# Attention and two expert layers: another order of attention units, sums of v in halves, and gate logits in four column tiles

## The chip, the cores and the metric

One core of a Trainium2 chip runs the whole program. The metric is the device time in microseconds (us) of one launch. In a profile, PE is TensorE (PEld its weight loads), DVE is VectorE, ACT is ScalarE, POOL is GpSimd and SP is the engine whose queue issues most of the DMAs.

## The reference

The input is q, k, v of shape (4, 8, 576, 64): four batches, eight heads, 576 tokens, all float32. Three things are computed, one behind the other:

```python
# attention, for each batch and head
q_d, k_d, v_d = mean over groups of 4 tokens of q, k, v      # 144 pooled tokens
out_d = softmax(q_d @ k_d.T / 8) @ v_d                       # "pooled" attention
local = softmax(where(|i - j| < 4, q @ k.T / 8, -1e9)) @ v   # "local" attention, a band of 7
x = repeat(out_d, 4) + local                                 # 2304 tokens x 512
# two mixture-of-experts layers, 8 experts, 512 -> 1024 -> 512
logits = x @ w_gate;  e = argmax(logits);  g = softmax(logits)[e]
y = relu(x @ w1[e]) @ w2[e] * g      # the first layer also times sigmoid((x @ w_output_gate)[e])
```

## The kernel before, in words

**Two parts.** The first part (0 to about 156 us) is the attention. The second is the two expert layers: tokens are sorted by expert, gathered in tiles of 128 rows, and multiplied by weights split into a high and a low part. Only the first part, its loads and the weights' first loads behind it are touched here.

**Units and slots.** Attention is cut into 34 units. A pooled unit `pBJ` is one pair of heads J of batch B over all 144 pooled tokens. A local unit `lI` is 128 consecutive tokens, all heads. Class `Order` (line 66) holds a list of their names, and every engine runs a loop over "slots" with it. In slot k, TensorE does the scores of unit k (`scores`, L980 pooled, L997 local), the gate logits of the local unit at place k-6 (`gate_logits`, L1056), the transposes of the probabilities of unit k-3 (`turn_probs`, L1009 pooled, L1015 local), the transposes of the rows of the local unit k-5 (`rows`, L1048), and the product with v of unit k-4 (`times_v`, L1028 pooled, L1038 local). VectorE in slot k does the maxima of unit k (`maxima`, L685 and L686, or L691 and L694), the sums of unit k-1 (`sums`, L703), the addition of pooled and local output for unit k-4 (`add_pooled`, L713), and the pooling of k and q for the pooled unit k+2 (`pool_pair`, L664 and L667). GpSimd subtracts the maxima of local unit k (`shift`, L383), normalises unit k-1 (`normalise`, L390 or L394), and in some slots adds up v over groups of four tokens (`sum_v`, L405 and L408). ScalarE does the exponentials (L521, L524) and copies out of PSUM (`probs_out` L493 and L496, `rows_out` L509, `logits_out` L515, `pooled_out` L502).

Every engine works through its own list in order, so a wait in one slot holds everything that stands behind it on that engine.

**v sums.** The four rows of each group of v lie in one buffer, `v4`, which is shared by all batches. Batch 0 is summed on VectorE in slot 2 with three additions of 72x1024 (`sum_first_v`, L674 to L676). Batches 1, 2 and 3 are summed on GpSimd, one addition of 72x1024 in each of three slots (4 to 6, 11 to 13, 19 to 21). The sync queue loads the next batch into `v4` when the sum of the one before is complete, and it loads the q and k of the batch after next right behind it.

**Loads.** The sync queue starts q and k of batch 0 pair by pair, then v4 of batch 0, two windows of v, q and k of batch 1 as a whole, two more windows, and then it waits for the first sum of v before it goes on. `kT` has 582 columns for each batch and pair.

**Gate logits.** For each local unit the transposed rows `xT` (four blocks of 128x128) are the fixed operand and the 16 gate columns the moving one: four products accumulate in one place of PSUM bank 7, the bank that also takes the transposes of `rows`. So `rows` of the next local unit waits until the logits are copied out (`l_copy`). A float32 product shows as two records in the profile (x8 in a row of L1056 is four products), a transpose as one.

Of the kernel before, what the change touches and what calls it, by code (L numbers as in the profile page):

```python
# [10 lines left out]
ALU = mybir.AluOpType  # L11
# [3 lines left out]
P = 128  # L15
# [22 lines left out]
SP_ROWS = S + 2 * BAND  # L38
WINDOWS, OUTS = 4, 3
# [26 lines left out]
class Order:  # L66


    def __init__(self):
        names = ("p00 p01 p02 p03 l0 p10 l1 p11 l2 p12 l3 p13 l4 p20 l5 p21 l6 p22 l7 p23 l8 "  # L70
# [4 lines left out]
        self.v_steps = {}  # L75
# [13 lines left out]
def attention_moe(nc, q_cols, k_cols, v_rows, w_gates1, moe_w1, moe_w2, w_gate2, w_gate2_t, moe2_w1, moe2_w2, out):  # L89
    ctx = ExitStack()  # L90
    with ctx:
# [59 lines left out]
        wg1 = sb_early("wg1", [P, KD, 2 * E])  # L151
# [3 lines left out]
        kT = sb_early("kT", [P, HP, B * SP_ROWS])  # L155
# [22 lines left out]
        def sb_routing(name, shape, dt=F32):  # L178
# [32 lines left out]
         l_mm, l_copy, cleared, counted, ident_done, band_done) = [sem(n) for n in (  # L211
             "consts tok_table wg_in v4_in pooled v_part v_pooled scored s_read shifted_in "
             "s_exp s_inv s_norm bank_full bank_read pv out_read x_ev x_tr x_copy "
             "l_mm l_copy cleared counted ident_done band_done").split()]
# [16 lines left out]
        qk_first = [sem(f"qk_first{pair}") for pair in range(HP)]  # L231
        qk_in = [None] + [sem(f"qk_in{b}") for b in range(1, B)]
# [8 lines left out]


# [28 lines left out]
        def _(sp):  # L271
            def load_qk(b, pairs, done):
                for cols, dram, rows in ((kT, k_cols, SP_ROWS), (qT, q_cols, S)):
                    sp.dma_start(cols[:, pairs, b * rows:(b + 1) * rows],
                                 dram[:, pairs, b * rows:(b + 1) * rows]).then_inc(done, 16)
# [16 lines left out]

            load_qk(0, slice(0, 1), qk_first[0])
            load_qk(0, slice(1, 2), qk_first[1])
            load_qk(0, slice(2, 3), qk_first[2])
            load_qk(0, slice(3, 4), qk_first[3])
            load_v4(0)
            load_windows(0)
            load_windows(1)
            load_qk(1, slice(0, HP), qk_in[1])  # L300
            load_windows(2)
            load_windows(3)
            for slot in order.slots:
                if slot == 2:
                    load_v4(1)
                    load_qk(2, slice(0, HP), qk_in[2])
                if slot in order.v_steps:
                    b, f = order.v_steps[slot]
                    if f == FACTOR - 1 and b + 1 < B:
                        load_v4(b + 1)  # L310
                        if b + 2 < B:
                            load_qk(b + 2, slice(0, HP), qk_in[b + 2])
# [10 lines left out]
            for layer, (w1, w2) in enumerate(((moe_w1, moe_w2), (moe2_w1, moe2_w2))):  # L323
# [14 lines left out]
                if layer == 0:  # L338
                    sp.wait_ge(v_pooled, B)
# [12 lines left out]
        def _(pool):  # L352
# [19 lines left out]
            g.memset(ones[:, :], 1.0).then_inc(tok_table, 1)  # L372
            g.memset(logits[:, :, :], 0.0).then_inc(tok_table, 1)
# [24 lines left out]
            def sum_v(b, f):  # L398

                total, part = v_sum[:, b % 2, :, :], v4[:, :, f, :]  # L400
                if f == 1:
# [3 lines left out]
                    g.tensor_tensor(total, v4[:, :, 0, :], part, ALU.add).then_inc(v_part, 1)  # L405
                else:
                    pool.wait_ge(v_part, (b - 1) * (FACTOR - 2) + f - 1)
                    g.tensor_tensor(total, total, part, ALU.add).then_inc(v_part if f < FACTOR - 1 else v_pooled, 1)  # L408

            for k in order.slots:  # L410
# [4 lines left out]
                if k in order.v_steps:  # L415
                    sum_v(*order.v_steps[k])
# [66 lines left out]
        def _(act):  # L483
            a = nc.scalar
            act.dma_start(wg1[:, :, :], w_gates1.rearrange("(k p) e -> p k e", p=P)).then_inc(wg_in, 16)
# [26 lines left out]

            def logits_out(i):
                act.wait_ge(l_mm, i + 1)
# [729 lines left out]
```

## Time and profile before

| what | value |
|---|---|
| runs, median (lowest to highest) | 782.36 us (780.44 to 783.4) |
| the profiled execution's own time | 783.84 us |
| its span, first to last instruction | 782.1 us |
| PE busy, share of the span | 727.1 us, 93% |
| DVE busy | 495.5 us, 63% |
| ACT busy | 332.4 us, 42% |
| POOL busy | 190.1 us, 24% |
| mean granted TensorE clock | 0.966 of full speed |
| DMA, mean over the span | 151 GB/s |
| first slices of the span, DMA | 252 to 265 GB/s until about 39 us |

The times of the span are counted from its first instruction. Most of the span belongs to the expert layers, where PE is busy nearly without a pause. The attention's last instruction is a copy of gate logits that starts at 155.64 us. "Idle before" in a row is the time in which the engine did nothing ahead of that instruction, with what ended it.

### The profile page before, as it was taken

What the parts mean: (1) busy time and instruction counts of PE and PEld (TensorE: products, weight loads), DVE (VectorE), ACT (ScalarE), POOL (GpSimd) and SP (SyncE); (2) the same over time, 40 slices, a digit from 0 to 9 for tenths busy, and PEclk for the clock granted to TensorE, in tenths of its full rate; (3) what the DMA queues carried; (4) which work ended last, traced back from release to release, by engine and by line L of the source; (5) the groups of instructions that cost most, each with busy time, mean ns of one, the idle gap of its engine ahead of it and who ended that gap; (6) DMA issues with size and microseconds to landing.
All of it is one profiled execution on the core that took longest, in us unless ns stands there. A gap on an engine that the chain in (4) does not pass through costs nothing.

```text
span 782.1 us, 15472 instructions
## 1 busy us (share of the span) xinstructions
PE 727.1 (93%) x4867; PEld 598.7 (77%) x4868; DVE 495.5 (63%) x942; ACT 332.4 (42%) x430; POOL 190.1 (24%) x238
## 2 busy tenths in 40 slices
PE   3598999989999999999999989999999999999993
PEld 2377888877888878888778768688888888888882
DVE  8768899289669888889897857613444513646100
ACT  2245456345246444455535350124445524646221
POOL 3378567010111111211111001011222211222111
PEclk9998899889999999999999988899999999999997
DMA  9966322849617544366462602511625624461100
GB/s 252 265 193 171 98 100 87 290 142 362 234 40 221 182 147 158 137 186 229 160 230 93 202 28 61 195 42 63 230 87 205 206 86 141 170 220 40 54 27 17
DMA packets 46582, 118.26 MB, mean 151 GB/s; under 512 B 5943, under 2 KB 5943, under 8 KB 45840
## 3 DMA queue, kind: packets, MB, share of 16 engines
q1 hardware_dynamic: 35552, 88.32, 34.7%
q0 software_dynamic: 7200, 22.55, 8.4%
q10 hardware_dynamic: 3792, 6.87, 2.4%
q8 instruction: 25, 0.41, 0.2%
q14 instruction: 13, 0.11, 0.0%
HBM read 100.68 MB, written 18.09 MB: 152 GB/s over the span
## 4 chain that ended last, share of the span: by engine, by line
PE 63%; DVE 16%; issue 9%; POOL 5%; DVEq 2%; ACT 2%; DMA 2%; POOLq 0%; ACTq 0%; SPq 0%
PE psum L1160 16%; PE psum L1132 15%; PE psum L1138 8%; PE psum L1165 8%; PE psum L1147 4%; DVE w_lo L741 3%; DVE psum L899 2%; PE psum L1118 2%; DMA staged<-in_v_rows 2%; PE psum L1063 2%; PE psum L1056 2%; DVE l_now L899 1%; PE psum L1180 1%; PE psum L1015 1%; DVE hid_lo L888 1%
## 5 line engine op out<-in xcount | busy, mean ns | idle before, releaser
L741 DVE TENSOR_TENSOR w_lo<-staged,w_hi 128x1024 f32 (+1 forms) x128 | 148.0, 1219 | 25.7 <-issue 23.0
L1160 PE MATMUL psum<-w_hi,hid_hi 128*128 128x512 f32 x352 | 141.6, 402 | 4.5 <-ACT hid_hi L595 2.9
L1132 PE MATMUL psum<-w_hi,x_hi 128*128 128x512 f32 x352 | 142.9, 406 | 1.6 <-ACT x_hi L574 1.6
L888 DVE TENSOR_TENSOR hid_lo<-psum,hid_hi 128x1024 fp32r<-128x1024 f32 x44 | 53.7, 1220 | 141.2 <-ACT hid_hi L595 141.2
L1132 PE MATMUL psum<-w_lo,x_hi 128*128 128x512 f32 x352 | 140.3, 399 | 0.0
L1160 PE MATMUL psum<-w_lo,hid_hi 128*128 128x512 f32 x352 | 137.9, 392 | 0.0
L545 ACT ACTIVATE w_hi<-staged 128x1024 f32 (+1 forms) x128 | 124.7, 1048 | 4.1 <-issue 3.7
L568 ACT ACTIVATE y_sb<-psum,gate_list 128x512 f32<-128x512 f32 x44 | 30.3, 690 | 203.3 <-PE psum L1165 200.2
L899 DVE CUSTOM_DVE_ANT_0 psum<-y_sb,wg 128x512 f32<-128x512 f32 x168 | 109.8, 723 | 0.0
L1138 PE MATMUL psum<-w_hi,x_lo 128*128 128x512 f32 x352 | 90.0, 398 | 3.3 <-DVE x_lo L882 3.3
L588 ACT ACTIVATE hid<-psum 128x1024 f32<-128x1024 f32 x44 | 45.2, 1027 | 99.6 <-PE psum L1138 99.6
L1165 PE MATMUL psum<-w_hi,hid_lo 128*128 128x512 f32 x352 | 87.1, 389 | 0.0
L1138 PEld LDWEIGHTS psum<-w_hi,x_lo 128*128 128x128 f32 x352 | 65.7, 188 | 21.4 <-DVE x_lo L882 5.9
L1160 PEld LDWEIGHTS psum<-w_hi,hid_hi 128*128 128x128 f32 x352 | 66.2, 188 | 18.6 <-issue 5.6
L1132 PEld LDWEIGHTS psum<-w_hi,x_hi 128*128 128x128 f32 x352 | 66.7, 190 | 15.4 <-DVE w_lo L741 2.0
L1132 PEld LDWEIGHTS psum<-w_lo,x_hi 128*128 128x128 f32 x352 | 66.8, 190 | 14.8
L1165 PEld LDWEIGHTS psum<-w_hi,hid_lo 128*128 128x128 f32 x352 | 66.1, 188 | 13.7
L1160 PEld LDWEIGHTS psum<-w_lo,hid_hi 128*128 128x128 f32 x352 | 66.2, 188 | 13.1
L882 DVE TENSOR_TENSOR x_lo<-psum,x_hi 128x512 fp32r<-128x512 f32 x44 | 30.2, 687 | 49.1 <-ACT x_hi L574 39.8
L459 POOL DMA_INDIRECT out<-y_sb,dst_now x22 | 22.6, 1029 | 116.6 <-ACT y_sb L568 116.6
L1147 PE MATMUL psum<-ident,hid 128*128 128x128 f32 x352 | 47.3, 279 | 0.0
L442 POOL DMA_INDIRECT x_in<-x_rows,src_now x19 | 23.3, 1226 | 98.6 <-PE psum L1118 98.6
(173 smaller groups left out, 909.7 us busy)
## 6 DMA issues: line engine op xcount, KB each, us to landing
staged<-in_moe_w SPq DMA_DIRECT2D x128, 512.0 KB, 5.4
y_rows<-y_sb POOLq DMA_DIRECT2D x22, 256.0 KB, 4.6
v_win<-in_v_rows SPq DMA_DIRECT2D x36, 140.0 KB
staged<-in_v_rows SPq DMA_DIRECT2D x8, 576.0 KB
x_rows<-x_out ACTq DMA_DIRECT2D x18, 256.0 KB, 2.1
kT<-in_k_cols SPq DMA_DIRECT2D x3, 1164.0 KB, 15.4
qT<-in_q_cols SPq DMA_DIRECT2D x3, 1152.0 KB, 19.0
wg<-in_w_gate_t ACTq DMA_DIRECT2D x1, 2048.0 KB, 11.1
```

The lines of the kernel that those rows point to most:

```text
L545: a.activation(w_hi[:, bass.ds(slot + c * PIECE, PIECE)], staged[:, c * PIECE:(c + 1) * PIECE], ACT.Copy).then_inc(hi_done[half], 1)
L568: a.activation(y_sb[:, :], psum[:, 5, :], ACT.Copy, scale=gate_list[:, bass.ds(j, 1)]).then_inc(y_ev, 1)
L588: a.activation(hid[:, :].rearrange("p (c n) -> p c n", c=2), psum[:, 0:2, :], ACT.Relu).then_inc(h_ev, 1)
L741: w.tensor_tensor(w_lo[:, at], staged[:, c * PIECE:(c + 1) * PIECE], w_hi[:, at].bitcast(F32), ALU.subtract).then_inc(lo_done[half], 1)
L882: w.tensor_tensor(lo, psum[:, 4, :], hi.bitcast(F32), ALU.subtract).then_inc(x_inT_ev, 1)
L888: w.tensor_tensor(lo, psum[:, 2:4, :], hi.bitcast(F32), ALU.subtract).then_inc(hT_lo, 1)
L899: w.tensor_tensor_reduce(psum[:, 6 + e % 2, :], y_sb[:, :], wg2[:, e, :], 1.0, 0.0, ALU.mult, ALU.add, l_now[:, e:e + 1]).then_inc(l_step, 1)
L1132: m.matmul(psum[:, c, :], x_hi[:, i, :], wt[:, o:o + 512], start=(i == 0 and wt is w_hi), stop=False)
L1138: ins = m.matmul(psum[:, c, :], x_lo[:, i, :], w_hi[:, o:o + 512], start=False, stop=(i == KD - 1))
L1147: ins = m.transpose(psum[:, 2 + i // 4, (i % 4) * P:(i % 4 + 1) * P], hid[:, i * P:(i + 1) * P], ident[:, :])
L1160: m.matmul(psum[:, 5, :], hid_hi[:, i, :], wt[:, o:o + DM], start=(i == 0 and wt is w_hi), stop=False)
L1165: ins = m.matmul(psum[:, 5, :], hid_lo[:, i, :], w_hi[:, o:o + DM], start=False, stop=(i == KF - 1))
```

## The change

- The order of units is another at the start: `l0 l1 p10 l2 p11 l3 p12 p13 l4` in place of `l0 p10 l1 p11 l2 p12 l3 p13 l4`. From `l4` on it is the same.
- The sums of v are cut in halves of 72x512 (c = 0 and 1). For batch 0, VectorE does half 0 and GpSimd half 1, both in slot 3. For batch 1, GpSimd does two halves' additions in each of slots 6, 7, 8; for batches 2 and 3 one in each of slots 10 to 15 and 18 to 23. `v_pooled` now counts halves.
- Loads: q and k of all batches pair by pair, each pair with its own semaphore; the first window ahead of v4; one pair of batch 1 ahead of the third window. The second v4 waits for both halves of the first. `kT` has 592 columns for each batch and pair.
- Gate logits: the 16 gate columns, padded to 32, are the fixed operand, and the four blocks of `xT` the moving one. The four products go to four column tiles (PSUM partitions 0, 32, 64, 96), each 32x128. ScalarE copies the 128x128 result (`parts_out`), and one product with a 128x16 table of ones (`sum_rows`) adds the four parts and turns them to 128x16 (`gate_logits`, now behind `turn_probs` in the slot). `logits_out` moves behind `probs_out`. For `l13` to `l17` the logits go to bank 0 or 2 and `rows` does not wait for the copy.

```diff
-        names = ("p00 p01 p02 p03 l0 p10 l1 p11 l2 p12 l3 p13 l4 p20 l5 p21 l6 p22 l7 p23 l8 "
+        names = ("p00 p01 p02 p03 l0 l1 p10 l2 p11 l3 p12 p13 l4 p20 l5 p21 l6 p22 l7 p23 l8 "
                  "l9 p30 l10 p31 l11 p32 l12 p33 l13 l14 l15 l16 l17").split()
...
-        for b, slots in ((1, (4, 5, 6)), (2, (11, 12, 13)), (3, (19, 20, 21))):
-            for f, slot in enumerate(slots, 1):
-                self.v_steps[slot] = (b, f)
+        self.v_steps = {k: [] for k in self.slots}
+        self.v_steps[3] = [(0, 1, f) for f in range(1, FACTOR)]
+        for b, slots in ((1, (6, 6, 7, 7, 8, 8)), (2, (10, 11, 12, 13, 14, 15)), (3, (18, 19, 20, 21, 22, 23))):
+            for i, slot in enumerate(slots):
+                self.v_steps[slot].append((b, i // (FACTOR - 1), i % (FACTOR - 1) + 1))
...
+        def logits_bank(i):
+            return 2 * (i % 2) if order.place(("local", i)) + TURN + 3 >= order.n else ps_x
...
             def load_v4(b):
                 if b:
-                    sp.wait_ge(v_pooled, b)
+                    sp.wait_ge(v_pooled, 2 * b)
...
-            load_qk(0, slice(0, 1), qk_first[0])
-            load_qk(0, slice(1, 2), qk_first[1])
-            load_qk(0, slice(2, 3), qk_first[2])
-            load_qk(0, slice(3, 4), qk_first[3])
+            for pair in range(HP):
+                load_qk(0, pair)
+            load_windows(0)
             load_v4(0)
-            load_windows(0)
             load_windows(1)
-            load_qk(1, slice(0, HP), qk_in[1])
+            load_qk(1, 0)
             load_windows(2)
+            for pair in range(1, HP):
+                load_qk(1, pair)
             load_windows(3)
...
+            g.memset(sum_rows[:, :], 0.0).then_inc(selected, 1)
+            for part in range(HP):
+                pool.wait_ge(selected, part + 1)
+                g.affine_select(out=sum_rows[:, :], in_=sum_rows[:, :], compare_op=ALU.not_equal, fill=1.0, base=-32 * part,
+                                pattern=[[-1, 2 * E]], channel_multiplier=1).then_inc(selected, 1)
...
+            def parts_out(i):
+                act.wait_ge(l_mm, i + 1)
+                act.wait_ge(l_sum, i)
+                a.activation(part_logits[:, :], psum[:, logits_bank(i), 0:P], ACT.Copy).then_inc(l_part, 1)
+
             def logits_out(i):
-                act.wait_ge(l_mm, i + 1)
-                a.activation(logits[:, i, :], psum[:, ps_x, 0:2 * E], ACT.Copy).then_inc(l_copy, 1)
+                act.wait_ge(l_sum, i + 1)
+                a.activation(logits[:, i, :], psum[:, logits_bank(i), P:P + 2 * E], ACT.Copy).then_inc(l_copy, 1)
...
-                if k == 2:
+                if k == 3:
                     sum_first_v()
...
             def rows(i, k):
                 pe.wait_ge(out_read, k + 1)
-                if i:
+                if i and logits_bank(i - 1) == ps_x:
                     pe.wait_ge(l_copy, i)
...
+            def gate_parts(i):
...
+                pe.wait_ge(x_copy, i + 1)
+                if logits_bank(i) != ps_x:
+                    pe.wait_ge(s_read, order.n)
+                    pe.wait_ge(l_copy, i - 1)
                 for pair in range(HP):
-                    ins = m.matmul(psum[:, ps_x, 0:2 * E], xT[i % 3][:, pair, :], wg1[:, pair, :],
-                                   start=(pair == 0), stop=(pair == HP - 1))
+                    ins = m.matmul(psum[32 * pair:32 * (pair + 1), logits_bank(i), 0:P], wg1[:, pair, :],
+                                   xT[i % 3][:, pair, :], start=True, stop=True)
                 ins.then_inc(l_mm, 1)
+
+            def gate_logits(i):
+                pe.wait_ge(l_part, i + 1)
+                m.matmul(psum[:, logits_bank(i), P:P + 2 * E], part_logits[:, :], sum_rows[:, :],
+                         start=True, stop=True).then_inc(l_sum, 1)
```

## Rows read from the trace of the kernel before

**Rows 1.** The page's second part: granted TensorE clock in 40 slices of 19.55 us
```profile
PEclk9998899889999999999999988899999999999997
```
**Rows 2.** Timeline of DVE: start us, us, engine, line, operation, [idle before <-releaser]
```profile
18.32 2.05 DVE L675 TENSOR_TENSOR v_sum<-v_sum,staged 72x1024 f32<-72x1024 f32 x1
20.40 1.22 DVE L676 TENSOR_TENSOR v_sum<-v_sum,staged 72x1024 f32<-72x1024 f32 x1
...
26.99 0.75 DVE L664 TENSOR_REDUCE k_pool<-kT 128x144 f32<-128x576 f32 x1 [3.04 <-DMA qT<-in_q_cols]
```
**Rows 3.** Timeline of POOL
```profile
17.25 2.04 POOL L394 TENSOR_TENSOR dprob<-dprob,dsum 72x576 f32<-72x576 f32 x1 [2.47 <-DVE dsum L704]
...
36.31 2.34 POOL L405 TENSOR_TENSOR v_sum<-staged 72x1024 f32<-72x1024 f32 x1 [4.18 <-DMA staged<-in_v_rows]
...
60.71 2.36 POOL L405 TENSOR_TENSOR v_sum<-staged 72x1024 f32<-72x1024 f32 x1
...
64.12 1.14 POOL L394 TENSOR_TENSOR dprob<-dprob,dsum 72x576 f32<-72x576 f32 x1
...
68.61 2.35 POOL L408 TENSOR_TENSOR v_sum<-v_sum,staged 72x1024 f32<-72x1024 f32 x1
```
**Rows 4.** Timeline of PE, 31 to 47 us
```profile
31.98 1.21 PE L997 MATMUL psum<-kT,qT 64*64 64x70 f32 x32
...
35.39 1.24 PE L980 MATMUL psum<-k_pool,q_pool 64*72 64x144 f32 x8
39.87 1.89 PE L1015 MATMUL psum<-ident,prob 128*70 128x128 f32 x8 [3.25 <-POOL prob L390]
...
42.85 1.21 PE L997 MATMUL psum<-kT,qT 64*64 64x70 f32 x32
...
45.95 1.98 PE L1038 MATMUL psum<-turned,v_win 70*64 70x64 f32 x32
```
**Rows 5.** Timeline of DVE: the first maximum of a pooled unit in slots 11, 15, 17, 28
```profile
57.13 0.75 DVE L685 TENSOR_REDUCE dmax<-psum 72x4 f32<-72x576 f32 x1
...
70.15 0.74 DVE L685 TENSOR_REDUCE dmax<-psum 72x4 f32<-72x576 f32 x1
...
80.26 0.76 DVE L685 TENSOR_REDUCE dmax<-psum 72x4 f32<-72x576 f32 x1 [0.48 <-PE psum L980]
...
119.55 0.74 DVE L685 TENSOR_REDUCE dmax<-psum 72x4 f32<-72x576 f32 x1
```
**Rows 6.** Timeline of PE, 71 to 85 us
```profile
71.68 0.72 PE L997 MATMUL psum<-kT,qT 64*64 64x70 f32 x32
74.26 1.89 PE L1056 MATMUL psum<-wg,xT 128*128 128x16 f32 x8 [1.86 <-ACT x_out L509]
...
84.01 0.76 PE L997 MATMUL psum<-kT,qT 64*64 64x70 f32 x32
```
**Rows 7.** Timeline of PE and ACT, the last slots of the attention
```profile
146.33 1.06 PE L1056 MATMUL psum<-wg,xT 128*128 128x16 f32 x8
...
149.69 1.89 PE L1056 MATMUL psum<-wg,xT 128*128 128x16 f32 x8
...
153.72 1.89 PE L1056 MATMUL psum<-wg,xT 128*128 128x16 f32 x8 [0.69 <-ACT x_out L509]
155.64 0.18 ACT L515 ACTIVATE logits<-psum 128x16 f32<-128x16 f32 x1 [1.98 <-PE psum L1056]
```
**Rows 8.** Timeline of PE and ACT: rows that bound the new operations
```profile
59.08 0.72 PE L997 MATMUL psum<-kT,qT 64*64 64x70 f32 x32
59.73 1.07 PE L1056 MATMUL psum<-wg,xT 128*128 128x16 f32 x8
60.64 0.67 PE L1009 MATMUL psum<-ident,dprob 72*72 72x72 f32 x8
...
159.45 2.92 PE L1063 MATMUL psum<-ones,earlier 128*128 128x128 f32 x24
...
60.04 0.29 ACT L502 ACTIVATE d_out<-psum 128x144 f32<-128x144 f32 x1 [0.42 <-ACT x_out L509]
```

More of the change, by code:

```diff
@@ L230, in attention_moe @@
         lo_done = [sem("w1_lo_done"), sem("w2_lo_done")]
-        qk_first = [sem(f"qk_first{pair}") for pair in range(HP)]
-        qk_in = [None] + [sem(f"qk_in{b}") for b in range(1, B)]
+        qk_in = [[sem(f"qk_in{b}_{pair}") for pair in range(HP)] for b in range(B)]
         v_in = [sem(f"v_in{r}") for r in range(WINDOWS)]
@@ L271, in _, with load_qk @@
         def _(sp):
[L272 to L275, printed above, removed]
+            def load_qk(b, pair):
+                for cols, dram, rows in ((kT, k_cols, K_COLS), (qT, q_cols, S)):
+                    sp.dma_start(cols[:, pair, b * rows:(b + 1) * rows],
+                                 dram[:, pair, b * rows:(b + 1) * rows]).then_inc(qk_in[b][pair], 16)
             def load_v4(b):
                 if b:
-                    sp.wait_ge(v_pooled, b)
+                    sp.wait_ge(v_pooled, 2 * b)
                 for c in range(2):
@@ L291, in load_windows @@
                     sp.dma_start(v_win[:, i % WINDOWS, half, :], v_rows[at:at + KS, :]).then_inc(v_in[i % WINDOWS], 16)
-            load_qk(0, slice(0, 1), qk_first[0])
-            load_qk(0, slice(1, 2), qk_first[1])
-            load_qk(0, slice(2, 3), qk_first[2])
-            load_qk(0, slice(3, 4), qk_first[3])
+            for pair in range(HP):
+                load_qk(0, pair)
+            load_windows(0)
             load_v4(0)
-            load_windows(0)
             load_windows(1)
-            load_qk(1, slice(0, HP), qk_in[1])
+            load_qk(1, 0)
             load_windows(2)
+            for pair in range(1, HP):
+                load_qk(1, pair)
             load_windows(3)
             for slot in order.slots:
[L304 to L309, printed above, removed]
+                for b, c, f in order.v_steps[slot]:
+                    if c == 1 and f == FACTOR - 1 and b + 1 < B:
                         load_v4(b + 1)
-                        if b + 2 < B:
-                            load_qk(b + 2, slice(0, HP), qk_in[b + 2])
+                        for pair in range(HP if b + 2 < B else 0):
+                            load_qk(b + 2, pair)
                 if order.unit(slot - 3, "local"):
@@ L396, in normalise, with sum_v @@
                                     ALU.mult).then_inc(s_norm, 1)
-            def sum_v(b, f):
-                total, part = v_sum[:, b % 2, :, :], v4[:, :, f, :]
+            def sum_v(b, c, f):
+                total, part = v_sum[:, b % 2, c, :], v4[:, c, f, :]
                 if f == 1:
@@ L414, in _ @@
                     normalise(k - 1)
-                if k in order.v_steps:
-                    sum_v(*order.v_steps[k])
+                for step in order.v_steps[k]:
+                    sum_v(*step)
             for layer in range(2):
@@ L528, in _ @@
                 if order.unit(k - TURN - 3, "local"):
-                    logits_out(order.units[k - TURN - 3][1])
+                    parts_out(order.units[k - TURN - 3][1])
                 if order.unit(k - 1):
@@ L533, in _ @@
                     probs_out(k - TURN)
+                if order.unit(k - TURN - 3, "local"):
+                    logits_out(order.units[k - TURN - 3][1])
                 if order.unit(k - TURN - 2, "local"):
@@ L719, in _ @@
             tables()
+            w.memset(wg1[:, :, 2 * E:], 0.0).then_inc(wg_padded, 1)
             pool_pair(0, 0)
@@ L984, in scores @@
                 i = order.units[k][1]
-                for got in qk_first if i == 0 else ():
+                for got in qk_in[((i + 1) * P - 1) // S]:
                     pe.wait_ge(got, 32)
-                last = ((i + 1) * P - 1) // S
-                if last:
-                    pe.wait_ge(qk_in[last], 32)
                 banks = local_scores(k)
@@ L993, in scores @@
                         b, g = divmod(i * SUBS + half, SUBS_A_BATCH)
-                        q0, k0 = i * P + half * QS, b * SP_ROWS + g * QS
+                        q0, k0 = i * P + half * QS, b * K_COLS + g * QS
                         for s in range(2):
@@ L1068, in _ @@
                 if order.unit(k - TURN - 3, "local"):
-                    gate_logits(order.units[k - TURN - 3][1])
+                    gate_parts(order.units[k - TURN - 3][1])
                 if order.unit(k - TURN):
                     turn_probs(k - TURN)
+                if order.unit(k - TURN - 3, "local"):
+                    gate_logits(order.units[k - TURN - 3][1])
                 if order.unit(k - TURN - 2, "local"):
```

41 lines of the change are left out of this document (22 added, 19 removed).

## The prediction

> **What bounds the kernel now.** I read the page first: the granted clock is low in two short places, slices 4 to 5 of 40 (59 to 98 us) and slices 8 to 9 (137 to 176 us) [rows 1]; the first lies in the attention and the second begins in its last slots, and only the attention is touched. The expert layers behind it (from 156 us) keep their instructions; I take them as shifted as a whole. So the question is when the last gate logits are copied: 155.64 + 0.18 = 155.8 us now [rows 7]. I went through the attention with the timelines of the engines, slot by slot, and found four stages.
>
> *Start, to slot 11.* In slot 3 DVE waits 3.04 us for q and k of batch 1, until 26.99 [rows 2]. Then POOL waits 4.18 us for the second v4, until 36.31, with the normalisation of l0 behind that wait [rows 3]; PE, which needs it, idles 3.25 us before its transposes at 39.87 [rows 4]. All this while products run at half pace, as their lengths show, though the granted clock reads full: a slot of pooled products takes PE 35.39 - 31.98 = 3.41 us [rows 4]. Slot 11's maxima start at 57.13 [rows 5].
>
> *Slots 11 to 28*, from 57.13 to 119.55, 62.4 us for 17 slots [rows 5]. Undisturbed, DVE sets the pace: four slots from 57.13 to 70.15 take 13.02, 3.26 a slot. At that pace 17 slots are 55.3. The surplus, 7.1 us, has its largest part in the two slots from 70.15 to 80.26, 10.1 where 6.5 would do [rows 5]. There POOL has had three additions of v of 2.35 us in three slots running, from 60.71 to 70.96 [rows 3]; local unit after local unit is shifted late, PE idles 1.86 us at 74.26, and then works at half pace (L1056 x8 takes 1.89, not 1.07 as in [rows 8]) until about 84.0 [rows 1, 6]. The three additions of batch 3 do the same in small.
>
> *Slots 28 to 33.* DVE has no pooling left; PE and DVE are nearly level.
>
> *The last slots.* From 146.33 on one slot takes 3.36, the next 4.03 us, and the last logits 2.10 more [rows 7]. PE does the logits (0.91 from start to start), the transposes, `rows` and the product with v; `rows` waits for the logits' copy. The last two run at half pace.
>
> **The change part by part.** *Start.* Until 17.1 us nothing differs but a memset of 128x64 on DVE (below 0.1) and POOL's table of ones, which lies in POOL's wait for its first unit. Slot 3 on DVE now holds maxima and sums of p03 and p02, 17.1 + 1.45 + 0.9 = 19.45, then three additions of 72x512, half of the 1.22 of L676 [rows 2], 0.6 each. POOL wants the same moments: one normalisation 1.14 (L394 alone, at 64.12) and three half additions of 2.35 / 2 = 1.18 [rows 3]. L394 took 2.04 and L675 2.05 where they lay side by side (17.25 and 18.32), against 1.14 and 1.22 alone [rows 2, 3], so I count them one behind the other: 19.45 + 3 x 0.6 + 1.14 + 3 x 1.18 = 26.0 at the latest for the first sum of v, 24.2 if they overlap fully. It was 21.6. I take 26.0, since the rows show the delay.
>
> The later first sum costs little, because the next unit is l1, whose data is there, and not p10, which waited for batch 1: its scores follow times_v(p00) at 26.0 + 1.2 = 27.2, where slot 5's scores started at 28.5 before. From here PE at half pace is the bound: a slot of pooled work is 3.41, some 0.7 more with the transposes of a local unit and 0.7 more with its product with v (L1015 1.89 and L1038 1.98, where L980 has 1.24) [rows 4]. Slot 6 at 30.6, slot 7 at 34.1, slot 8 at 38.2, slot 9 at 43.0. Before, slot 7 began at 35.39, slot 8 only at 42.85: 35.39 + 3.41 would have been 38.8, had PE not waited [rows 4]. POOL meets its wait for v4 now in slot 6, with the normalisations of l0 and l1 done, at about 36.3 as before: what lies ahead of v4 in the queue is the same and the load is issued 4.4 us later, onto a queue that is not yet empty. From 36.3 POOL has six half additions (7.1) and three shifts or normalisations (1.14 each) to the end of slot 8, 46.8. Slot 9's shift is then at 46.8, its exponential and sum on DVE by 49.5, so slot 11's maxima can start between 49.5 (POOL's limit) and 55.8 (PE at half pace all the way: 43.0, then slots 9 and 10 of 5.1 and 6.5 with `rows` of 1.0 and gate logits of 1.3 in them, and 1.2 for the scores). The half pace ended at about 53 before; PE is now without a pause from 27 and has the large local transposes from 35 on, so I let it end near 45 and put slot 11 at 52.8. Gain 57.1 - 52.8 = 4.3, bounds 1.3 and 7.6. One new wait: v4 of batch 2 is issued at 46.8, as before, but is wanted in slot 10 and not 11; with a landing some 7 us later (about 54) POOL stands 3 us with the shift of l4 behind it. DVE needs that shift in slot 13, near 59, and POOL has it at 58.6, so I count nothing; uncovered it is up to 3.
>
> *Slots 11 to 28.* Additions of 1.18 in six slots stand for 2.35 in three. POOL's load for two slots is 2 x 1.12 + 1.14 + 2 x 1.18 = 5.7, below DVE's 6.5. So the idle of PE at 74.26 and the half pace behind it should go, and the pace is DVE's, 3.26. What is late next is DVE itself, no further gain. A new wait: where two local units follow each other, `rows` of the second waits for a logits copy that now stands behind `probs_out` (1.0 us) on ACT; twice some 0.8 us on PE, of which I count 0.5 in all. 62.4 - 55.3 - 0.5 = 6.6; bound from below 2 (the stall at 72 moves but is not gone), from above 7.1.
>
> *Gate logits.* Four products of 32x128 cost, with four tiles at work, what L997 shows: 16 products in four tiles take 0.65 us (59.08 to 59.73) for 70 columns, each tile eight records; two records of 128 columns are 0.65 / 8 x 2 x 128 / 70 = 0.30. One behind the other they cost like full products, L1063: 2.92 / 24 x 8 = 0.97 [rows 8]. I take 0.40, near the row that is tiled. The adding product is a quarter of L1056, 0.91 / 4 = 0.23 (59.73 to 60.64) [rows 8]. Together 0.63 for 0.91, a gain of 0.28 a unit on PE, bounds +0.38 and -0.29. ACT has a copy of 128x128, 0.28 by the 0.29 of 128x144 [rows 8]; it lies beside `turn_probs` (0.6 to 0.9 on PE) and ACT has room. Where DVE sets the pace none of this counts.
>
> The Trainium skill, "TensorEngine Tiling", Key Properties, says that a change of tiling mode drains TensorE. The kernel changes mode already at L997 to L1056 without a visible gap [rows 8]; the change adds one more per unit. By the rule the gain of 0.28 would shrink, the sum by less than 1 us.
>
> *Tail.* Slots 28 to 34: four gates, 0.28 each, half of it covered by DVE: 0.6. Two slots that still have transposes: PE's 0.28 less each, 0.6. In the slot of 146.33 `rows` waits now for logits, copy and two handovers, 1.07 + 0.18 + 0.15 = 1.4 [rows 7]; after, for 0.40 + copy and handover 0.38 + 0.23 = 1.0: 0.4. In the slot of 149.69, at half pace, 1.89 + 0.33 = 2.2 against 0.8 + 0.38 + 0.46 = 1.6: 0.6. The last: 2.10 against 1.64 + 0.24 = 1.9: 0.2 [rows 7]. Here the copy has no cover, as `turn_probs` is over. Sum 2.4. With products one behind the other it is -1.2 for the first six, then 1.58 against 1.4, 2.8 against 2.2 and 3.0 against 2.1, -2.9 in all.
>
> **Sum.** 4.3 + 6.6 + 2.4 = 13.3. The profiled execution took 783.84 (span 782.1 and 1.7 around it): 783.8 - 13.3 = 770.5. The median of the runs is 1.5 lower, 782.4, which would give 769.1. I put the time at 770.
>
> **Rivals.**
> 1. *Slower: PE falls to half clock in the steady part.* With DVE the pace, PE idles some tenth of each pair, and has less to do with the gates. Each fall costs as in [rows 6]: from 71.68 to 84.01 a pair took 12.3 where 6.5 would do, 5.8. From three falls on the gain of 13.3 is gone: 783.8 - 13.3 + 17.4 = 787.9. For: the clock fell once already after a pause of 1.86. Against: the clock reads 9 tenths or more in both slices from 98 to 137 us [rows 1], where DVE sets the pace in part already.
> 2. *The four column tiles work one behind the other.* 1.20 a unit for 0.91. Tail -2.9 in place of +2.4: 783.8 - 4.3 - 6.6 + 2.9 = 775.8. For: the weights use all 128 rows, and no row of before has four such tiles. Against: L997 shows that tiles of 64 do overlap [rows 8].
> 3. *The start gives nothing, waits move.* The half pace lasts to slot 11 (gain 1.3) and v4 of batch 2 stops POOL for 3: 783.8 - 1.3 + 3 - 6.6 - 2.4 = 776.5. For: both long waits of the start are for DMAs [rows 2, 3]. Against: the units moved ahead need batch 0 only.
> 4. *More:* half pace ends at 38 (slot 11 at 49.5, gain 7.6) and the tail keeps full clock (1.5 for the last slots, and 2 in the sorting behind): 783.8 - 7.6 - 6.6 - 2.4 - 3.5 = 763.7.
>
> **How the numbers follow.** Forecast 0.50 (own range 765 to 775), rival 1 0.10, rival 2 0.12, rival 3 0.16, rival 4 0.12. About 0.5% (3.9 us) is what a measurement can tell from no change. Slower is rival 1, 0.10. Same takes the upper end of rivals 2 and 3 and a mild rival 1, 0.08. Faster has the rest, 0.82. The range 761 to 781 leaves out most of rival 1 and the ends of the others.
>
> **What would show it.** Right: POOL waits for v4 in slot 6 at about 36; slot 11's L685 at 50 to 56; from there to slot 28's no PE clock below full and 3.3 a slot; the four gate parts from start to start in 0.3 to 0.5; last logits at about 142. Wrong: half-pace rows between 60 and 120, gate parts of 0.9, or the first sum of v later than 27 with PE idle behind it. What would make the time wrong though the attention is right: expert layers that do not shift as a whole.

## The result, and the profile after

The changed kernel takes 775.31 us (median of 20 runs, 771.81 to 782.75) against 781.87 for the kernel before on the same chip (20 runs, 777.69 to 785.04): a ratio of 0.9941, 95% interval 0.9916 to 0.9967. By the ratio it is faster by 4.6 us (2.6 to 6.6), by the medians by 6.6, where 12 to 13 were forecast. The changed kernel's runs lie in two groups: 13 from 771.8 to 777.2, and 7 from 780.2 to 782.8. The mean granted clock was 0.953 to 0.960 in those seven and 0.955 to 0.976 in the thirteen, so it leans with the time but doesn't divide the groups. A run more than 1.5% above the fastest of its kernel is left out of a ratio, though not of a median; this touches two runs of e2 and one of e7 below.

The profiled execution took 775.24 us (span 773.6), against 783.84 and 782.1 before. This execution is one of the thirteen. The profile page's row of the granted clock, to lay beside [rows 1]; a slice is now 19.3 us:

```profile
PEclk9999989989999999999999998899999999999998
```

The low place from 59 to 98 us is gone; the slices from 97 to 116 and from 155 to 174 us read 8. The view by windows locates both (columns: window, length, busy us of PE, PEld, DVE, ACT and POOL with their instructions, granted clock, DMA share, GB/s):

```profile
60.00:66.00 6.00, 6.00 (x84) 4.78 (x82) 5.08 (x9) 2.25 (x5) 3.46 (x4) 1.00 0.83 223
66.00:107.00 41.00, 37.30 (x733) 30.25 (x733) 39.88 (x70) 23.77 (x50) 33.09 (x30) 1.00 0.39 119
112.00:116.00 4.00, 4.00 (x50) 3.70 (x48) 2.31 (x4) 2.08 (x5) 2.22 (x2) 0.50 0.04 11
...
160.00:168.00 8.00, 7.72 (x44) 7.49 (x44) 6.25 (x10) 0.30 (x2) 2.22 (x2) 0.65 0.33 75
```

From 66 to 107 us the granted clock is full and DVE is busy 97% of the time; then, from 112 to 116, the clock reads 0.50, TensorE's lower level of 1.2 GHz. Now DVE's timeline: the first sum of v, and the first maxima in slots 11, 13, 19, 26 and 28, beside [rows 2] and [rows 5].

```profile
19.46 0.66 DVE L689 TENSOR_TENSOR v_sum<-staged 72x512 f32<-72x512 f32 x1
20.16 1.52 DVE L690 TENSOR_TENSOR v_sum<-v_sum,staged 72x512 f32<-72x512 f32 x1
21.71 1.63 DVE L691 TENSOR_TENSOR v_sum<-v_sum,staged 72x512 f32<-72x512 f32 x1
...
56.43 0.75 DVE L700 TENSOR_REDUCE dmax<-psum 72x4 f32<-72x576 f32 x1 [3.94 <-PE psum L996]
...
65.12 0.75 DVE L700 TENSOR_REDUCE dmax<-psum 72x4 f32<-72x576 f32 x1 [0.46 <-PE psum L996]
...
84.72 0.74 DVE L700 TENSOR_REDUCE dmax<-psum 72x4 f32<-72x576 f32 x1
...
107.59 0.74 DVE L700 TENSOR_REDUCE dmax<-psum 72x4 f32<-72x576 f32 x1
...
116.34 0.75 DVE L700 TENSOR_REDUCE dmax<-psum 72x4 f32<-72x576 f32 x1 [0.48 <-PE psum L996]
```

Slot 11 is hardly earlier (57.13 before), and DVE waited 3.94 us for TensorE ahead of it. From slot 13 to 19 the pace is 19.60 / 6 = 3.27 a slot. From 26 to 28 two slots take 8.75. PE's timeline says why, beside [rows 4, 6, 7]:

```profile
30.51 1.24 PE L996 MATMUL psum<-k_pool,q_pool 64*72 64x144 f32 x8
...
43.02 1.21 PE L1010 MATMUL psum<-kT,qT 64*64 64x70 f32 x32
...
52.97 1.08 PE L1061 MATMUL psum<-ident,xT 128*128 128x128 f32 x4 [1.03 <-ACT logits L528]
...
55.14 1.24 PE L996 MATMUL psum<-k_pool,q_pool 64*72 64x144 f32 x8
...
61.38 1.92 PE L1028 MATMUL psum<-ident,prob 128*70 128x128 f32 x8
...
105.81 0.43 PE L1074 MATMUL psum<-xT,wg 128*32 128x128 f32 x8
106.17 1.07 PE L1028 MATMUL psum<-ident,prob 128*70 128x128 f32 x8
107.07 0.29 PE L1080 MATMUL psum<-sum_rows,part_logits 128*128 128x16 f32 x2
109.27 0.63 PE L1061 MATMUL psum<-ident,xT 128*128 128x128 f32 x4 [1.90 <-ACT logits L528]
...
113.15 1.98 PE L1051 MATMUL psum<-turned,v_win 70*64 70x64 f32 x32
...
117.91 0.60 PE L1061 MATMUL psum<-ident,xT 128*128 128x128 f32 x4
...
159.76 7.52 PE L1086 MATMUL psum<-ones,earlier 128*128 128x128 f32 x40
```

The scores of slots 6, 9 and 11 still show 1.2 us, half pace, where full pace is 0.7; the half pace ends only at 63 us, while the granted clock reads 1.00 already from 60 to 66. Ahead of 109.27 PE has stood 1.90 us for a copy of the logits, and some 2 us later its products are at half pace (L1051 1.98, not 1.15) until about 117.9. ACT's timeline shows that copy and what stands ahead of it, and the last one of all:

```profile
106.31 0.28 ACT L524 ACTIVATE part_logits<-psum 128x128 f32<-128x128 f32 x1 [1.51 <-PE psum L1074]
107.48 0.67 ACT L534 ACTIVATE prob<-prob 128x560 f32<-128x560 f32 x1 [0.89 <-POOL prob L391]
108.05 1.00 ACT L501 ACTIVATE turned<-psum 70x1024 f32<-70x1024 f32 x1
108.96 0.17 ACT L528 ACTIVATE logits<-psum 128x16 f32<-128x16 f32 x1
...
148.70 0.18 ACT L528 ACTIVATE logits<-psum 128x16 f32<-128x16 f32 x1 [0.48 <-PE psum L1080]
```

The parts are copied at 106.31 and summed by 107.4, but the copy of the sum stands behind the exponential, which waits for POOL's shift, and behind `probs_out`. POOL's timeline, beside [rows 3], has that shift (waiting for DVE's maxima) and both waits for v4:

```profile
19.62 1.50 POOL L402 TENSOR_TENSOR dprob<-dprob,dsum 72x576 f32<-72x576 f32 x1 [1.16 <-DVE dsum L719]
21.09 1.70 POOL L413 TENSOR_TENSOR v_sum<-staged 72x512 f32<-72x512 f32 x1
22.87 2.93 POOL L416 TENSOR_TENSOR v_sum<-v_sum,staged 72x512 f32<-72x512 f32 x2
...
36.44 1.27 POOL L413 TENSOR_TENSOR v_sum<-staged 72x512 f32<-72x512 f32 x1 [1.01 <-DMA staged<-in_v_rows]
...
56.76 1.27 POOL L413 TENSOR_TENSOR v_sum<-staged 72x512 f32<-72x512 f32 x1 [3.07 <-DMA staged<-in_v_rows]
...
106.26 1.12 POOL L391 TENSOR_TENSOR prob<-prob,row_max 128x560 f32<-128x560 f32 x1 [2.21 <-DVE row_max L709]
```

**Where 8.5 us of span came from.** Slot 11's maxima: 57.13 to 56.43, 0.7. Slots 11 to 28: 62.4 to 59.9, 2.5. Slot 28 to the last logits: 36.1 to 32.4, 3.7. Sorting behind it: 18.4 to 19.8, a loss of 1.4 (L1086 x40 took 7.52 us, with the clock at 0.65 from 160 to 168, against 5.97). The expert layers, from the first product of w1 on: 608.1 to 605.1, 3.0. That last part has the same instructions; in the other profiles of this study it ranges from 605.1 to 611.6 with no order, so I don't credit the change with it. It also means that the whole times of single profiles can't be compared to better than some 6 us; below, stages are compared.

### The profile page after: what moved, and what is told of

Read it like the earlier page. It is cut to its first block, busy times and chain, and to the rows that moved or that the text cites. A ratio compares the mean times of both kernels' runs of the same rounds, so it can differ in the third digit from the quotient of the medians.

```text
span 773.6 us, 15643 instructions
## 1 busy us (share of the span) xinstructions
PE 721.6 (93%) x4903; PEld 589.3 (76%) x4904; DVE 494.5 (64%) x943; ACT 336.2 (43%) x448; POOL 194.2 (25%) x255
## 4 chain that ended last, share of the span: by engine, by line
PE 66%; DVE 18%; issue 9%; DVEq 2%; ACT 2%; POOL 1%; DMA 1%; POOLq 0%; SPq 0%; ACTq 0%
PE psum L1185 16%; PE psum L1157 15%; PE psum L1163 8%; PE psum L1190 8%; PE psum L1172 3%; DVE w_lo L757 3%; DVE psum L915 3%; PE psum L1028 2%; PE psum L1143 2%; PE psum L1051 2%; DVE l_now L915 1%; PE psum L1205 1%; PE psum L1086 1%; DVE hid_lo L904 1%; PE psum L1041 1%
## 5 line engine op out<-in xcount | busy, mean ns | idle before, releaser
L757 DVE TENSOR_TENSOR w_lo<-staged,w_hi 128x1024 f32 (+1 forms) x128 | 148.1, 1220 | 24.9 <-issue 21.8
```

Source lines behind the costliest of these rows:

```text
L757: w.tensor_tensor(w_lo[:, at], staged[:, c * PIECE:(c + 1) * PIECE], w_hi[:, at].bitcast(F32), ALU.subtract).then_inc(lo_done[half], 1)
```

## The experiments

Theory A: the start and the pace gained less than forecast because TensorE stays at half pace early and falls back after the wait for the logits' copy. Theory B: the change's parts are worth less than worked out even at full pace. The expectations name a rival to A for the falls of the clock: TensorE's work has become sparser with the shorter gate products. Each kernel ran beside the kernel before; "ratio" is to that, with its 95% interval.

**e1 and e2: the two halves of the change, each alone.** e1 has the order, the halved sums of v and the loads, with the old gate logits; e2 has the old order with the new gate logits.

Schematically:

```diff
 e1, against the change                     e2, against the kernel before
-    gate_parts(i) ... gate_logits(i)       -    gate_logits(i)
+    gate_logits(i)   # as before           +    gate_parts(i) ... gate_logits(i)   # as in the change
```

> The new order of units, the halved sums of v and the new loads alone, with the gate logits of before. Theory (T): the change lost its gain in two places. (1) From 19.75 to 25.95 us PE waits for the first sum of v, and products stay at half pace until about 63 us. (2) `rows` of a local unit that follows a local unit waits for a logits copy that now stands behind `probs_out`, 1.0 us in slot 10 and 1.9 us in slot 26, and the second pause brings PE's clock down for 7 us. With the old gates (2) is gone, (1) stays, and the last slots are as before: slot 28's first maximum about 114 (changed kernel 116.3), last logits about 150.5, time 776 to 778. Rival (R): PE's clock falls because its work has become sparser with the shorter gate products; then the same place is quiet here too, as the gates are long again, and the time is the same 776 to 778: this run doesn't tell T from R, it sizes the part of the gates.

> The new gate logits alone, order and sums of v as before. T: start and the stall of POOL at 60 to 74 us as before; the last slots gain some 3.8 us as in the changed kernel; `rows` of l9 waits behind `probs_out` again (1 to 2 us) and may bring the clock down: 778 to 781. R: PE is sparser in all slots, so more half-pace stretches than before, 782 to 786.

Measured: e1 774.98 us (770.58 to 781.47, 12 runs), ratio 0.9925 (0.9897 to 0.9954). e2 778.64 (774.32 to 787.46, 12 runs), 0.9958 (0.9926 to 0.999). If they added up, both would be 0.9925 x 0.9958 = 0.988; the change has 0.9941, no better than e1 alone, a difference only just clear of the noise. So they hurt each other, or one of them brings a wait. e1 came out below the 776 to 778 expected: its half pace ended at 36.8 us, and slot 28 was at 109.22, not 114. e2's profile has the wait in the old order too; a timeline of PE:

```profile
114.75 0.63 PE L1067 MATMUL psum<-ident,xT 128*128 128x128 f32 x4 [1.91 <-ACT logits L531]
...
119.35 1.98 PE L1057 MATMUL psum<-turned,v_win 70*64 70x64 f32 x32
```

The same 1.9 us, and half pace until 126. Two further stretches at half pace in e2, from 68.6 and from 81.5 us, stand behind pauses of 1.15 and 1.57 us for which the trace names no releaser; the kernel before has one stretch at half pace between 60 and 110 us. So the rival isn't excluded here. Five of e2's twelve runs are at 780.7 to 787.5. In e1, whose copy stands ahead of the exponential, the two slots from 26 to 28 take 6.5 us, not 8.75 (one of its twelve runs is still at 781.5, with a granted clock of 0.953).

**e3: the logits' copy ahead of `probs_out`.**

```diff
+                if order.unit(k - TURN - 3, "local"):
+                    logits_out(order.units[k - TURN - 3][1])
                 if order.unit(k - TURN):
                     probs_out(k - TURN)
-                if order.unit(k - TURN - 3, "local"):
-                    logits_out(order.units[k - TURN - 3][1])
```

> The changed kernel with one edit: on ScalarE the logits' copy stands ahead of `probs_out` again. T: the pauses of 1.0 and 1.9 us ahead of `rows` shrink below 0.5, the clock stays full around 110 us, slot 28's first maximum near 113, time 3 to 5 us below the changed kernel (770 to 772), and the group of executions above 780 goes. R: no change in the time beyond 1 us, half pace comes all the same.

Measured: 772.5 us (770.8 to 776.65, 6 runs), ratio 0.9899 (0.986 to 0.9938). PE's timeline:

```profile
49.19 0.63 PE L1061 MATMUL psum<-ident,xT 128*128 128x128 f32 x4 [3.01 <-ACT logits L528]
```

The wait is not gone: 3.01 us here, 0.99 at 108.14. Ahead of the copy the exponential is left, and with it POOL and its v4. Half pace followed the wait of 3.01 until about 61; no fall followed that of 0.99, and slots 26 to 28 take 6.5 us. The ratio's interval overlaps that of the change.

**e5: sum and copy of the logits right behind the parts**, ahead of the exponential, where the next unit is local too (l0 and l8).

```diff
                     parts_out(i)                     # ACT; on PE the same with gate_parts, gate_logits
+                    if copied_early(i):              # the next unit is local, and the bank is bank 7
+                        logits_out(i)
```

> The changed kernel with one edit: for the two local units that a local unit follows (l0 and l8), the adding product stands right behind the gate parts on PE, and the logits' copy right behind the parts' copy on ScalarE, so ahead of the exponential of that slot. What the traces so far say: the copy is late not only for `probs_out` but for the exponential ahead of it, which waits for GpSimd's `shift` (with the copy ahead of `probs_out` alone, `rows` still waited 3.01 and 0.99 us). Theory T: then no PE wait for a logits copy above 0.5 us remains, the clock stays full from about 60 to the end of the attention, and the time is 4 to 6 us below the changed kernel: 769 to 771, with no executions at 780. Rival R (the clock falls because PE is sparser): falls come elsewhere, time 774 to 776.

Measured: 773.53 us (771.0 to 775.68, 6 runs), ratio 0.9892 (0.9867 to 0.9918), beside 0.988 from e1 x e2. Slots 26 to 28 take 6.5 us, and there is no wait for the logits' copy. But the clock did not stay full, as a timeline of PE shows:

```profile
82.25 1.14 PE L1047 MATMUL psum<-turned,v_sum 72*64 72x144 f32 x8 [1.80 <-issue]
```

Half pace follows this pause ("issue": the trace names no releaser) until about 92.5, and an earlier pause of 1.78 us (for `x_out`, ahead of 49.90) is followed by half pace until 55. Falls elsewhere are what the rival said; the time lies between the two expectations (769 to 771 and 774 to 776). None of the 12 runs of e3 and e5 is above 776.7, where 7 of the change's 20 were at 780 or more.

**e4: twelve products of 128x128x128 into a free bank** in PE's wait before the first product with v, to see whether the early half pace can be lifted.

```diff
+                if k == TURN + 1:
+                    pe.wait_ge(tok_table, 11)
+                    for _ in range(12):
+                        m.matmul(psum[:, ps_x, 0:P], earlier[:, :], ones[:, :], start=True, stop=True)
                 if order.unit(k - TURN - 1):
                     times_v(k - TURN - 1)
```

> The changed kernel with one edit: in slot 4, in PE's wait for the first sum of v, it does 12 full float32 products of 128x128x128 into an unused bank (extra work, nothing reads it), some 6 us at half pace. T: products reach full pace by the end of them and slots 5 to 11 are no longer set by PE but by POOL and DVE: slot 11's first maximum at 50 to 53 in place of 56.4, time 3 to 6 us lower (769 to 772). R: the pace falls back within a few slots, since PE then waits for DVE in every slot, and slot 11 stays near 56; 775.

Measured: 774.43 us (770.01 to 779.64, 11 runs), ratio 0.992 (0.989 to 0.9949). PE's timeline:

```profile
19.57 4.40 PE L1102 MATMUL psum<-ones,earlier 128*128 128x128 f32 x24
25.98 1.13 PE L1041 MATMUL psum<-turned,v_sum 72*64 72x144 f32 x8 [2.02 <-POOL v_sum L416]
27.04 1.21 PE L1010 MATMUL psum<-kT,qT 64*64 64x70 f32 x32
```

Two microseconds of wait are left, and the pace stays half, until 36.7. It tells nothing on what full pace from 26 us would give; e8 repeats it with twenty.

**e6: both halves of v in one slot**, three slots a batch as before, for batches 2 and 3.

```diff
-... (2, (10, 11, 12, 13, 14, 15)), (3, (18, 19, 20, 21, 22, 23))
+... (2, (11, 12, 13)), (3, (19, 20, 21))        # c = 0 and c = 1 in the same slot
```

> The changed kernel with one edit: for batches 2 and 3 both halves of each addition of v stand in one slot again (slots 11 to 13 and 19 to 21, as before the change). T: POOL is overfull there again, from slot 13 to 17 two slots take some 10 us in place of 6.5 with a pause of PE above 1 us and half pace behind it, in part again in slots 21 to 25; 4 to 7 us above the changed kernel (779 to 782). Rival S: the even spread was worth nothing, since v of batch 2 is now late in slot 10 and POOL idles 3 us for it, which this edit also takes away: 773 to 776.

Measured: 778.09 us (774.38 to 781.29, 9 runs), ratio 0.9952 (0.9925 to 0.9978), some 3 us slower than the change by the medians, with intervals that overlap. A timeline of its PE:

```profile
49.37 1.09 PE L1061 MATMUL psum<-ident,xT 128*128 128x128 f32 x4 [3.50 <-ACT logits L528]
...
91.54 0.42 PE L1074 MATMUL psum<-xT,wg 128*32 128x128 f32 x8 [1.68 <-ACT x_out L517]
...
92.72 1.97 PE L1051 MATMUL psum<-turned,v_win 70*64 70x64 f32 x32
```

The stall expected for slots 13 to 17 did not come: they keep 3.27 a slot, though here PE was at half pace until 62, and POOL has a gap of 1.32 us between the additions of batch 2 where the kernel before has none. The stall of batch 3 came: slots 22 to 24 take 9.3 us, with half pace from 92.7 to 99.6, where the change takes 6.9. So this profile shows 2.5 us for the spread of the additions, in one of the two places.

**e7: the first sum of v wholly on DVE.**

```diff
-        self.v_steps[3] = [(0, 1, f) for f in range(1, FACTOR)]
-                total = v_sum[:, 0, 0, :]
+                total = v_sum[:, 0, :, :]        # three additions of 72x1024
```

> The changed kernel with one edit: VectorE does both halves of the first sum of v in slot 3, GpSimd none of it. T: the first sum is complete at about 23.5 us in place of 25.9, PE's pause of 6.2 us shrinks to 3.8, all of slots 4 to 7 come 1.5 to 2.5 us earlier; POOL still meets v of batch 1 at about 36, so slot 11 gains 0 to 1.5: time 774 to 775. Rival U (the start is set by PE's late release at 25.9): the gain is kept to the end, 772 to 773.

Measured: 774.28 us (768.88 to 780.44, 6 runs), ratio 0.9871 (0.9835 to 0.9907). The first product with v starts at 24.18; in the change the sum was ready at 25.80. The ratio's interval lies just below that of the change (0.9916 to 0.9967), but it leaves out the run of 780.44, the medians give 0.9905, and the six runs spread over 11 us, so no more than "not slower" is said. The profile holds something else, again on PE's timeline:

```profile
111.32 0.63 PE L1064 MATMUL psum<-ident,xT 128*128 128x128 f32 x4 [1.91 <-ACT logits L531]
...
114.33 1.15 PE L1054 MATMUL psum<-turned,v_win 70*64 70x64 f32 x32
```

The change's wait for the logits' copy, 1.91 us, with no fall of the clock behind it: slots 26 to 28 take 6.6 us. The wait by itself costs next to nothing there; the half pace that may follow it costs the 2 to 3 us of these two slots.

**e8: e5 with twenty products** in place of e4's twelve.

> The early copy for l0 and l8 together with 20 full products of 128x128x128 into an unused bank in PE's wait of slot 4 (extra work, nothing reads it). T: products are at full pace from 26 us and stay so, as the wait of 3.9 us that broke it in the kernel with 12 such products is gone; slot 11's first maximum at 48 to 51, time 766 to 769. R: full pace is lost again between 26 and 60, time as with the early copy alone.

Measured: 769.92 us (768.74 to 772.43, 5 runs), ratio 0.985 (0.9824 to 0.9875). This is the time that was forecast for the change, reached by other means. PE's timeline:

```profile
19.73 5.67 PE L1111 MATMUL psum<-ones,earlier 128*128 128x128 f32 x40
26.32 0.71 PE L1047 MATMUL psum<-turned,v_sum 72*64 72x144 f32 x8 [0.93 <-POOL v_sum L419]
...
36.60 0.72 PE L1016 MATMUL psum<-kT,qT 64*64 64x70 f32 x32
42.54 1.17 PE L1028 MATMUL psum<-ident,dprob 72*72 72x72 f32 x8 [5.22 <-ACT turned L504]
...
52.74 0.71 PE L1002 MATMUL psum<-k_pool,q_pool 64*72 64x144 f32 x8
```

Full pace from 26 us, and again from 52.7 to the last slots. Slot 11 is at 53.51, slot 28 at 110.07, the last logits at 141.07 (142 forecast). In between is a pause of 5.22 us with half pace behind it, and POOL's timeline names its origin:

```profile
37.14 1.26 POOL L416 TENSOR_TENSOR v_sum<-staged 72x512 f32<-72x512 f32 x1 [3.49 <-DMA staged<-in_v_rows]
```

A faster PE reaches the wait for v4 sooner: 3.49 us, not 1.01. Four more kernels follow from this.

**e9: POOL's additions one slot later; e10: the first sum on DVE; e11: both** (each on top of e8); **e12: the twenty products alone, on the change.**

```diff
 e9
-        ... ((1, (6, 6, 7, 7, 8, 8)), (2, (10, 11, 12, 13, 14, 15)), ...
+        ... ((1, (7, 7, 8, 8, 9, 9)), (2, (11, 12, 13, 14, 15, 16)), ...
```

> e8 with POOL's additions of v moved one slot later: batch 1 in slots 7, 7, 8, 8, 9, 9 (was 6, 6, 7, 7, 8, 8), batch 2 in slots 11 to 16 (was 10 to 15). Theory (POOL's wait for v4 holds back the shift behind it): in e8 POOL stood 3.49 us for v4 of batch 1, to 37.14, and 4.80 for v4 of batch 2, to 57.03, each time with a local shift behind it, and PE then paused 5.22 us at 42.5 and worked at half pace to 51.8. With the additions behind these shifts the pause at 42.5 should be under 2 us, the first maxima of slot 11 at 51 or earlier (53.5 in e8), the time 766 to 768. Rival (v_sum of batch 1 is itself late): the sums are done one slot later and the products with v of batch 1 wait for them; slot 11 at 53.5 or later, time 770 to 773.

> e8 with the first sum of v wholly on DVE (three additions of 72x1024) and none on POOL in slot 3. Theory (side by side DVE and POOL slow one another, 1.5 us for an addition of 0.66 alone): the first sum is ready at 23.5 to 24 in place of 26, the first product with v follows, and later waits stay: 769 to 770. Rival (the start is bound by the loads): slot 11 at the same place within 0.5 us of e8, time the same 770. Third: DVE's later maxima in slots 4 and 5 come later and push all: 771 to 772.

> e8 with both edits, the later additions on POOL and the first sum on DVE. If the gains add: 765 to 767, and the fastest of the set. If both only move the same wait: no faster than the better of the two alone.

> The changed kernel with 20 further products of 128x128x128 into a free bank in TensorE's wait before the first product with v, and nothing else; the copies of the logits stand as in the change (e4 had 12 such products, e8 20 of them with the early copies). Theory (both the fill and the early copy are needed): full pace from 26, but rows of l1 and of l9 wait 1 to 5 us for the logits' copy at slots 10 and 27, and half pace follows each: 772 to 774. Rival (the fill's length alone made e8's gain): 769 to 770.5. Other rival (the fill does nothing in either): 774 to 775.

Measured: e9 772.29 us (771.8 to 775.78, 6 runs), ratio 0.99 (0.9864 to 0.9937). e10 770.21 (767.44 to 772.08, 6), 0.985 (0.9814 to 0.9886). e11 771.47 (769.69 to 772.62, 6), 0.9874 (0.9839 to 0.9909). e12 774.17 (768.29 to 778.89, 6), 0.9896 (0.9844 to 0.9947).

e9's wait for v4 is gone (POOL starts its addition at 37.14 with no idle time before it), but a timeline of its PE shows the rival of that expectation:

```profile
48.19 1.23 PE L1047 MATMUL psum<-turned,v_sum 72*64 72x144 f32 x8 [4.63 <-POOL v_sum L419]
```

Nearly the same pause, now at the product with v of batch 1: POOL works without a break from 34.95 to 48, so at full pace the landing of v4 at 37 and the six additions behind it hold PE in both orders. Slot 11 did come at 50.64, as the theory had it and 2.9 us before e8's; e9 lost that again, with half pace from 77 to 83.7 and from 103.8 to 110, the second with no pause above 0.6 us close ahead of it. e10's timeline of PE says the same of the first sum:

```profile
24.91 0.71 PE L1050 MATMUL psum<-turned,v_sum 72*64 72x144 f32 x8
...
43.57 1.18 PE L1031 MATMUL psum<-ident,dprob 72*72 72x72 f32 x8 [6.75 <-ACT turned L507]
```

1.4 us earlier at 24.91, and all of it given back in the pause (5.22 became 6.75). Neither edit beats e8, nor do both.

e12 has e8's products without its early copy. Its six runs are three at 768.3 to 772.2 (granted clock 0.961 to 0.972) and three at 776.1 to 778.9 (0.957 each). The lower three are at e8's times, so the fill gives what it gives without the early copy. That the upper three are what the early copy takes away is a reading from one profile, which is one of them; its PE timeline shows the fall:

```profile
106.61 0.63 PE L1061 MATMUL psum<-ident,xT 128*128 128x128 f32 x4 [1.91 <-ACT logits L528]
107.81 1.10 PE L1010 MATMUL psum<-kT,qT 64*64 64x70 f32 x32
...
118.63 0.43 PE L1074 MATMUL psum<-xT,wg 128*32 128x128 f32 x8
```

From slot 26 to 28 it takes 9.1 us, e8 6.5; from there to the last logits 33.6, e8 31.0. Where the clock fell behind the wait of 1.91 us, e12 loses 5.1 us on this stretch. This can't be all that divides the change's two groups of runs: its own profile has the wait and the fall, and is in the lower group. No run of the upper one was profiled. Of the 23 runs of e8 to e11, all with the early copy, none is above 775.8.

## Why the prediction missed, step by step

**Right.** The first sum of v was ready at 25.8 (26.0 forecast), with the additions of DVE and POOL counted one behind the other. The Trainium skill, "SBUF — State Buffer", section "SBUF: two separate sides", says that DVE and GpSimd share a pair of ports which one instruction locks while the other fully blocks; the rows of 19.46 to 25.8 agree (DVE's addition, 0.66 alone, takes 1.52 beside POOL's normalisation of 19.62, and ends 0.6 after it). PE's scores came at 30.51, 33.94, 38.09 and 43.02 in slots 6 to 9 (30.6, 34.1, 38.2, 43.0 forecast). POOL's wait for v4 ended at 36.44 in slot 6 (36.3), that of batch 2 lasted 3.07 (up to 3). The steady pace is DVE's, 3.27 (3.26). The four gate parts take 0.36 from start to start (0.40), which settles rival 2: the column tiles overlap. The Trainium skill, "TensorEngine Tiling (Array Packing)", Key Properties, says that a change of tiling mode drains TensorE; here no cost of it is seen, as L1074 and L1028, of two modes, start at 105.81 and 106.17, 0.36 apart.

**Wrong: "I let it end near 45 and put slot 11 at 52.8."** The half pace lasted to 63 in the profiled run, and slot 11 came at 56.43, 0.6 above the bound worked out for half pace all the way, of which 1.03 is the wait for the logits. Gain 0.7 and not 4.3. But the end of the half pace isn't a property of the kernel: in e1 and e3 to e7, whose start is nearly the same, it ended between 35 and 38, and slot 11 came at 49.1 to 53.8. The forecast value lies among these. What failed first is that one value was taken for something that differs from execution to execution; the case of half pace to slot 11 was in the rows and in rival 3. And full pace, once there, was taken to last. It did not in any of these six: half pace came again behind waits of 1.8 to 3.9 us that ended at 41.8 to 50.3 us, and slots 11 to 13 took 7.7 to 11.4 us in place of 6.5.

**Wrong: "of which I count 0.5 in all"**, the wait of `rows` for a logits copy. The mechanism was named, but with `probs_out` alone ahead of the copy. Ahead of it stands `exps` as well, which waits for POOL's shift, and that for DVE's maxima. The direct waits were 1.03 and 1.90, and the first of them is small because PE was at half pace: where PE was at full pace up to this wait it was 3.92 (e4), 3.50 (e6) and 3.01 (e3), and in e7 and e12, where half pace had come back ahead of it, 1.03 again. Behind the second the clock fell, as behind the pause of 1.86 before [rows 6]: the forecast used exactly that row for rival 1, but did not ask which new wait of the change could be as long. With this wait and a fall, slots 26 to 28 took 8.75, 9.5, 8.9 and 9.1 us (the change, e2, e4, e12); with the copy early or the wait down to 0.99, 6.5 (e1, e3, e5, e8). In e7 the wait of 1.91 stayed and the clock did not fall, nor behind one of 1.64 in e6 (6.6 in both), so a fall behind such a wait is likely and not certain. Together with slot 11 to 13, still at half pace (8.7 us in place of 6.5), it leaves 2.5 of the 6.6 forecast for slots 11 to 28. In between, slots 13 to 26 keep 3.27 a slot.

**Wrong in size: the tail**, 3.7 and not 2.4: the last slots kept full pace (L1074 x8 takes 0.42 to 0.43 there; the old form took 1.89 at half pace [rows 7]), but the sorting behind gave back 1.4.

**Rival 3** (half pace to slot 11, v4 of batch 2 stops POOL, 776.5) describes the profiled run's start, and its time is near, by luck in part: 3.0 us of the profile's gain of 8.5 lie in the expert layers; its price of 3 us for POOL's wait didn't fall due, since PE at half pace came later than POOL.

**Left open.** In e5 and e7 PE pauses of 1.8 to 3.6 us with no releaser in the trace ("issue") precede further falls; no kernel tested their cause. Whether sparser work on TensorE makes falls more likely, the rival named above, was not settled. Nor is it known why the half pace of the start ends at 35 in one execution and at 63 in another, or what puts a run of the change in its upper group.

## What to carry to other kernels

When an edit inserts a step on an in-order queue, list everything that stands ahead of it there and what each of those waits for; a result that another engine needs should be copied out before the step that depends on the slowest engine. Price a new wait of some 2 us on TensorE with the half pace that may follow it (here 1.9 us cost up to 5), and look at the single runs and not only at their median: here they form two groups, and one profile shows only one of them. Where a lever frees one engine, look for the load or sum that it now meets early: in e8 the scores of slot 9 were 6.4 us earlier than in the change (36.60 for 43.02), the transposes behind them only 1.6 (42.54 for 44.16).

## What the runs showed of the hardware

- The granted clock reads 1.00 in the profile from 0 to 60 us of the change while every product takes nearly twice its later time (scores 1.24, later 0.71). Twenty filler products of 5.7 us ahead of the wait ended this at 26 us in e8 (24.9 to 26.3 in e8 to e12); twelve, with 2.02 us of wait behind them, didn't.
- Pauses of 1.86 to 1.91 us in front of short products were followed by the lower clock in five profiles (before, the change, e2, e4, e12), for 7 to 11 us each, and in one (e7) not. Pauses of 1.1 us at 74 to 77 us in e8, e10 and e12 were not; one of 1.68 in e6 was, and one of 1.64 in the same profile was not.
- A product of 128x32 weights with 128 columns in each of four column tiles takes 0.36 us for all four at full pace (0.59 at half), and the product that adds them 0.15 (at 140.52, start to start). The copy between them adds 0.40 us of wait where nothing covers it.
